# A three-stage float32 kernel on one core: attention in 64-token chunks with stacked 128-row contractions, two batches in step

**Profiler page.** The page is one execution under the profiler, slowest core; times in us unless marked ns, Lnnn a source line. Parts: engine busy times, 40 slices in busy tenths (PEclk is TensorE's granted clock), DMA queues, the critical chain, the costliest instruction groups (busy, mean ns, idle before and its releaser), DMA issues.

```text
span 680.6 us, 13476 instructions
## 1 busy us (share of the span) xinstructions
PE 666.0 (98%) x4361; PEld 556.4 (82%) x4362; DVE 283.4 (42%) x603; ACT 213.1 (31%) x500; POOL 367.3 (54%) x227
## 2 busy tenths in 40 slices
PE   7999999999999999999999999999999999999997
PEld 6767777687888888888888888888998998998996
DVE  4666666682232332331432232345364076056041
ACT  2555555502222222222122122233533334244212
POOL 3655556147459999999999996988030010000000
PEclk9999999979999999999999999999999999999999
DMA  9998887206934334444344442351121002100102
GB/s 278 327 291 251 262 250 220 54 17 205 322 140 154 128 123 149 139 152 137 124 141 138 139 154 77 98 157 44 37 68 57 16 19 75 47 1 6 58 1 79
DMA packets 59065, 87.43 MB, mean 128 GB/s; under 512 B 5440, under 2 KB 32352, under 8 KB 58912
## 3 DMA queue, kind: packets, MB, share of 16 engines
q1 hardware_dynamic: 40736, 63.69, 30.1%
q0 software_dynamic: 3440, 11.27, 5.6%
q10 hardware_dynamic: 14848, 11.90, 5.6%
HBM read 70.84 MB, written 17.84 MB: 130 GB/s over the span
## 4 chain that ended last, share of the span: by engine, by line
PE 92%; DVE 4%; ACT 2%; DMA 1%; issue 1%; SPq 0%; DVEq 0%; ACTq 0%
PE ps L839 33%; PE ps L829 22%; PE ps L765 6%; PE ps L719 4%; PE ps L733 3%; PE ps L876 3%; PE ps L836 3%; PE ps L840 2%; PE ps L751 2%; PE ps L746 2%; PE ps L827 2%; PE ps L830 2%; PE ps L857 1%; PE ps L1017 1%; PE ps L698 1%; PE ps L932 1%
## 5 line engine op out<-in xcount | busy, mean ns | idle before, releaser
L622 POOL TENSOR_TENSOR w_lo<-stage,w_hi 128x1024 f32 x48 | 115.1, 2399 | 8.0 <-POOL w_hi L620 8.0
L620 POOL TENSOR_TENSOR w_hi<-stage,zero 128x1024 f32 x48 | 92.8, 1934 | 7.3 <-issue 7.3
L829 PE MATMUL ps<-w_lo,w_hi 128*128 128x288 f32 (+1 forms) x252 | 86.0, 341 | 0.0
L839 PE MATMUL ps<-w_lo,ht_hi 128*128 x184 | 72.8, 396 | 0.0
L839 PE MATMUL ps<-w_lo,xt_hi 128*128 x184 | 72.8, 395 | 0.0
L576 POOL TENSOR_TENSOR q_blocks<-q_in,consts_sb 64x576 f32<-64x576 f32 x30 | 42.1, 1402 | 49.1 <-PE ps L751 42.9
L1429 DVE TENSOR_TENSOR xt_lo<-ps,xt_hi 128x512 fp32r<-128x512 f32 x25 | 17.3, 691 | 121.2 <-ACT xt_hi L1103 121.2
L1116 ACT CAST ht_hi<-ps 128x512 fp32r<-128x512 f32 x50 | 26.9, 591 | 124.5 <-PE ps L876 124.5
L829 PE MATMUL ps<-w_hi,w_lo 128*128 128x288 f32 (+1 forms) x189 | 64.5, 342 | 0.0
L829 PE MATMUL ps<-w_hi 128*128 128x288 f32 (+1 forms) x189 | 64.5, 341 | 0.0
L839 PE MATMUL ps<-w_hi,ht_hi 128*128 x161 | 63.7, 396 | 0.0
(11 more groups left out here) (208 smaller groups left out, 1481.0 us busy)
## 6 DMA issues: line engine op xcount, KB each, us to landing
stage<-in_w SPq DMA_DIRECT2D x64, 512.0 KB, 3.6
y_slots<-y_sb ACTq DMA_DIRECT2D x24, 256.0 KB, 2.2
q_in<-in_q_t SPq DMA_DIRECT2D x16, 288.0 KB, 4.3
k_in<-in_k_t SPq DMA_DIRECT2D x16, 288.0 KB, 5.2
v_in<-in_v_n SPq DMA_DIRECT2D x16, 288.0 KB, 5.8
x_rows<-x_sb ACTq DMA_DIRECT2D x16, 288.0 KB, 3.5
out<-out_sb SPq DMA_DIRECT2D x16, 256.0 KB, 2.0
kn_in<-in_k_n SPq DMA_DIRECT2D x16, 240.0 KB, 5.1
```

The source lines that it names most:

```text
L620: nc.gpsimd.tensor_tensor(hi, stage[:, j % HP, :], zero[:, 0:1].broadcast_to([P, PIECE]), ALU.add).then_inc(hi_done, 1)
L622: nc.gpsimd.tensor_tensor(lo, stage[:, j % HP, :], hi.bitcast(F32), ALU.subtract).then_inc(split_done, 1)
L829: nc.tensor.matmul(to, *p, start=False, stop=False)
L839: nc.tensor.matmul(to, *p, start=False, stop=False)
```

**Timings so far.**

| what | value |
|---|---|
| time, median of 3 runs | 681.91 us (681.27 to 682.77) |
| span of the profiled execution | 680.6 us |
| TensorE (PE) busy | 666.0 us, 98% |
| TensorE weight loads (PEld) busy | 556.4 us, 82% |
| VectorE (DVE) busy | 283.4 us, 42% |
| ScalarE (ACT) busy | 213.1 us, 31% |
| GpSimd (POOL) busy | 367.3 us, 54% |
| moved by DMA | 87.43 MB, mean 128 GB/s |

**Task.**

```python
# attention: q, k, v (4, 8, 576, 64)
scores = scale * np.matmul(q, k.transpose(0, 1, 3, 2))
gamma = 1.0 - 2.0 ** (-5.0 - np.arange(H))
Dmat = np.where(rel >= 0, gamma[:, None, None] ** rel, 0.0)      # causal decay, no softmax
attn = np.matmul(scores * Dmat, v)
x = attn.transpose(0, 2, 1, 3).reshape(4, 576, 512)

# mixture of experts: w1 (8, 512, 1024), w2 (8, 1024, 512); one expert a token
logits = x @ w_gate
local_gate = sigmoid(x @ w_local)
# a token takes argmax(logits), or the expert of the token before where local_gate >= 0.5
x = softmax(logits)[e] * (relu(x @ w1[e]) @ w2[e])

# gated unit: w_in (512, 1024), w_spatial (576, 576), w_out (512, 512)
h = relu(x @ w_in); u, v = halves of h
out = (u * (w_spatial @ layernorm(v) + b_spatial)) @ w_out
```

**Modification.** Attention takes chunks of 64 tokens, and two batches go through in step (a "duo": 8 duos of 9 chunks, 72 steps). The masked scores lie in the lower 64 rows under q's upper 64 rows, and the state lies above v, so that one contraction over 128 rows gives state times q plus scores times v. The state is brought forward in the same way: an identity above the scaled k, against the state above v. All matmuls of attention are 128x64 column tiles, heads (or the two chunks of a token tile) in the two column halves; the q of the scores is padded by k's zero rows. Masks and output decays are done three chunks at a time for both batches; state copies are shared by ScalarE (even heads) and VectorE (odd heads). Parts of the second halves of the two weight buffers hold attention's operands, so expert 0's weights are split (ScalarE high parts, GpSimd low parts) after attention during routing, and expert 1's in routing and the first tiles. Routing uses 128 lanes (18 columns), and VectorE makes the one-hots of six columns at once.

```diff
-CHUNK = 96
+CHUNK = 64
+LANES = 128
...
+    GRP = 3
+    NG = NC // GRP
+    DUOS = B // 2 * HP
+    GROUPS = DUOS * NG
+    TPD = 2 * S // C
+    assert NC == NG * GRP and NC % 2 == 1 and 2 * S % C == 0
+    UNITS = [(k, k + TPD // 2 + 1) for k in range(TPD // 2)] + [(TPD // 2,)]
+    NU = len(UNITS)
...
+    q_probs = place("q_probs", [P, 3, 2, 2, S], F32)
+    state_v = place("state_v", [P, 2, 2, NC, 2, DH], F32)
+    attention_end = cursor[0]
+    cursor[0] = base + 4 * W
+    k_pad = place("k_pad", [P, 2, 2, 2, S], F32)
+    x_turned = place("x_turned", [P, 2, 2, NC, CH], F32)
+    warm = x_turned[:, 0, 0, 0:P // CH, :].rearrange("p c i -> p (c i)")
+    assert cursor[0] <= base + 8 * W
+    cursor[0] = base + 12 * W
+    eye_k = place("eye_k", [P, 3, 2, NC - 1, 2, DH], F32)
...
-        score_ps = ps[0:C, 0:3, 0:2 * C]
-        out_ps = ps[:, 3:5, 0:C]
-        turn_ps = [ps[0:C, 5, 0:P + G], ps[0:C, 7, 0:P + G]]
-        state_ps = ps[:, 6, 0:DH]
+        WIDE = GRP * CH
+        score_ps = ps[:, 0:2, 0:2 * WIDE]
+        out_ps = ps[:, 2:4, 0:2 * WIDE]
+        state_ps = ps[:, 4, 0:2 * DH]
+        turn_ps = ps[:, 5:8, 0:2 * (P + G)]
...
+            for n in range(1, DUOS):
+                u, r = n % 2, n % 3
                 if n >= 2:
-                    sp.wait_ge(q_scaled, 2 * (n - 1))
+                    sp.wait_ge(scores_ready, NC * (n - 1))
+                for ab in range(2):
+                    sp.dma_start(k_pad[0:DH, u, ab, :, :], by_width(k_t, n, ab)).then_inc(k_here[u], 16)
+                if n >= 3:
+                    sp.wait_ge(out_ready, NC * (n - 2))
+                for ab in range(2):
+                    sp.dma_start(q_probs[0:DH, r, ab, :, :], by_width(q_t, n, ab)).then_inc(q_here[r], 16)
+                if n >= 3:
+                    sp.wait_ge(state_sum, (NC - 1) * (n - 2))
+                for ab in range(2):
+                    sp.dma_start(k_rows(r, ab), by_token(k_n, n, ab)[:, 0:NC - 1, :]).then_inc(kn_here[r], 16)
+                if n >= 2:
+                    sp.wait_ge(out_ready, NC * (n - 1))
+                for ab in range(2):
+                    sp.dma_start(v_rows(u, ab), by_token(v_n, n, ab)).then_inc(v_here[u], 16)
                 if n == 2:
-                    sp.wait_ge(first_q, 2)
-                    sp.wait_ge(first_k, 1)
-                sp.dma_start(q_in[:, u, :], q_t[ds(n, 1)].rearrange("a p s -> (a p) s")).then_inc(q_here[u], 16)
-                sp.wait_ge(out_ready, n * NC + NC)
-                sp.dma_start(k_in[:, hp, :], k_t[ds(n, 1)].rearrange("a p s -> (a p) s")).then_inc(k_here[hp], 16)
-                sp.wait_ge(k_scaled, n + 1)
-                sp.dma_start(kn_in[:, u, 0:NC - 1, :],
-                             k_n[ds(n, 1)].rearrange("a (c p) r -> p (a c) r", p=C)[:, 0:NC - 1, :]).then_inc(kn_here[u], 16)
-                sp.dma_start(v_in[:, hp, :, :], v_n[ds(n, 1)].rearrange("a (c p) r -> p (a c) r", p=C)).then_inc(v_here[hp], 16)
-                if n == 1:
                     sp.dma_start(consts[:, DECAYS - P:NCONST - P], consts_dram[:, DECAYS:NCONST]).then_inc(consts_in, 16)
-                if n:
-                    weights_in(*PAIRS[n - 1])
-            weights_in(*PAIRS[-1])
+            for m in range(EARLY - HP):
...
+            zero_probs(0, slice(WIDE, S))
+            zero_state(0)
+            pool.wait_ge(k_decay_in, 16)
+            pool.wait_ge(kn_first, 32)
+            for ab in range(2):
+                scale_k(0, ab, slice(0, GRP))
+            zero_probs(1, slice(0, S))
+            pool.wait_ge(kn_here[0], 32)
+            for ab in range(2):
+                scale_k(0, ab, slice(GRP, NC - 1))
+            zero_state(1)
+            zero_probs(2, slice(0, S))
             nc.gpsimd.memset(lists_tok[:, :, :], 0.0).then_inc(slots_now, 1)
+            for n in range(1, DUOS):
+                pool.wait_ge(kn_here[n % 3], 32 * (n // 3 + 1))
+                for ab in range(2):
+                    scale_k(n, ab, slice(0, NC - 1))
+            def weights_lo(m):
+                e, j = m // NP_E, m % NP_E
+                hi, lo = (w[:, e, j * PIECE:(j + 1) * PIECE] for w in (w_hi, w_lo))
+                pool.wait_ge(hi_done, m + 1)
+                nc.gpsimd.tensor_tensor(lo, stage[:, m % HP, :], hi.bitcast(F32), ALU.subtract).then_inc(split_done, 1)
+            for m in range(NP_E):
+                weights_lo(m)
...
+                if 5 <= t < 5 + 2 * NP_E and t % 2:
+                    weights_lo(NP_E + (t - 5) // 2)
...
-                pe.wait_ge(probs_ready, n * NC + c + 1)
-                nc.tensor.matmul(score_ps[:, k, :], k_in[:, hp, c * C:(c + 1) * C],
-                                 q_blocks[:, u, :, c * C:(c + 1) * C]).then_inc(scores_ready, 1)
...
+                if c % GRP == 0 and G_ >= 2:
+                    pe.wait_ge(probs_ready, 2 * (G_ - 1))
+                for ab in range(2):
+                    for h in range(2):
+                        mm = nc.tensor.matmul(score_ps[columns(h), G_ % 2, ab * WIDE + at:ab * WIDE + at + CH],
+                                              k_pad[:, u, ab, h, t], q_probs[:, r, ab, h, t])
+                mm.then_inc(scores_ready, 1)
...
+                states_in(n, c)
+                for ab in range(2):
+                    for h in range(2):
+                        mm = nc.tensor.matmul(state_ps[columns(h), ab * DH:(ab + 1) * DH], eye_k[:, r, ab, c, h, :],
+                                              state_v[:, u, ab, c, h, :])
...
-                if c:
-                    pe.wait_ge(state_ready, (NC - 1) * n + c + 2)
-                    for h, d in enumerate(heads):
-                        nc.tensor.matmul(out_ps[d, k, :], state[:, (c - 1) % 2, :],
-                                         q_blocks[:, u, h, c * C:(c + 1) * C],
...
+                        mm = nc.tensor.matmul(out_ps[columns(h), G_ % 2, ab * WIDE + at:ab * WIDE + at + CH],
+                                              state_v[:, u, ab, c, h, :], q_probs[:, r, ab, h, t])
...
+                for p, (c, ab) in enumerate(halves(tl)):
+                    mm = nc.tensor.matmul(turn_ps[columns(p), U % 3, slot * (P + G):(slot + 1) * (P + G)],
+                                          x_turned[:, n % 2, ab, c, :], ident_gate[:, n % HP, :])
...
+            for G_ in range(GROUPS):
+                n, g = G_ // NG, G_ % NG
+                for s in range(GRP):
+                    c = GRP * g + s
+                    if c < NC - 1:
+                        state_of(n, c)
+                    output(n, c)
+                    if G_ + 2 < GROUPS:
+                        scores((G_ + 2) // NG, (G_ + 2) % NG * GRP + s)
+                    if g == 0 and n:
+                        for tl in ((), (7, 3), (8, 4))[s]:
+                            turn(n - 1, tl)
+                    elif g == 1:
+                        for tl in ((), (0,), (5,))[s]:
+                            turn(n, tl)
+                    elif g == 2:
+                        for tl in ((), (1,), (6, 2))[s]:
+                            turn(n, tl)
+            for tl in (7, 3, 8, 4):
+                turn(DUOS - 1, tl)
...
+            def even_state(n, c):
+                act.wait_ge(state_sum, (NC - 1) * n + c + 1)
+                nc.scalar.mul(state_v[0:DH, n % 2, :, c + 1, 0, :], state_ps[0:DH, :].rearrange("p (a e) -> p a e", a=2),
+                              float(chunk_decay[2 * (n % HP)])).then_inc(state_even, 1)
...
+                m = len(UNITS[k])
+                nc.scalar.copy(x_sb[:, u, k::TPD // 2 + 1, :][:, 0:m, :],
+                               turn_ps[:, U % 3, 0:m * (P + G)].rearrange("p (a r) -> p a r", a=m)).then_inc(rows_copied, 1)
...
+            store_rows(DUOS - 1)
+            for m in range(NP_E):
+                weights_hi(m)
...
+            for t in range(1, 3):
+                h_of(t)
+                weights_hi(NP_E + HP + 2 * t - 2)
+                xt_hi_of(t + 1)
+                ht_hi_of(t)
+                weights_hi(NP_E + HP + 2 * t - 1)
+                store_y(t - 1)
...
+            def mask(G_, h):
+                n, g = G_ // NG, G_ % NG
+                rows = slice(h * DH, (h + 1) * DH)
+                dve.wait_ge(scores_ready, GRP * (G_ + 1))
+                nc.vector.tensor_tensor(q_probs[DH:P, n % 3, :, h, g * WIDE:(g + 1) * WIDE],
+                                        score_ps[rows, G_ % 2, :].rearrange("p (a i) -> p a i", a=2),
+                                        inside_c[rows, n % HP:n % HP + 1, :].broadcast_to([CH, 2, WIDE]),
+                                        ALU.mult).then_inc(probs_ready, 1)
...
+                nc.vector.tensor_scalar(state_v[0:DH, n % 2, :, c + 1, 1, :], state_ps[DH:P, :].rearrange("p (a e) -> p a e", a=2),
+                                        float(chunk_decay[2 * (n % HP) + 1]), None, ALU.mult).then_inc(state_odd, 1)
+            def out_decay(G_):
+                n, g = G_ // NG, G_ % NG
```

(200 more changed lines are left out.)

367 lines of the change are left out of this document (130 added, 237 removed).

**After the run.** New time over old: 1.0409, so slower.

The changed kernel takes 709.6 us (median of 4 runs, 708.98 to 711.25) beside 681.68 us for the kernel before (681.27 to 682.77): a ratio of 1.0409, 95% interval 1.0395 to 1.0423. It is slower by 28 us, where 32 us less had been forecast. The page of the profiled execution (span 709.5 us) answers to the earlier trace rows; the columns of the last lines are busy us, mean ns, idle time before and what ended it.

A forecast was written before the change was run, and what follows sets the result against it. The prediction took TensorE to bound attention before the change and the DMA queues after it. From 681.9 us it took 36 us for attention's earlier end and added 4 us lost before the first tile: 650 us, between 632 and 668.

The forecast's parts named there:

- A step falls to 0.9 to 1.26 us: Attention on TensorE: each of 72 steps takes 0.9 to 1.26 us instead of 1.33, 65 to 91 us in all.
- The DMA queues become the limit: Attention's loads: some 24.5 MB at 268 GB/s take 91 us, so attention ends at about 95 us instead of 131.
- Behind attention 4 us are lost: Attention's end to first tile: 28.5 us instead of 24.4, with expert 0's splits on GpSimd ahead of the gathers.
- The rival named for the slower side: Attention: TensorE, starved by the queues, drops to half clock; steps of 1.9 us take 137 us, about 700 us; slower 0.07.

**Why the forecast was wrong.**

The forecast was 650 us: attention ending at 95 us instead of 131, and 4 us given back behind it. Measured were 709.6 us: attention ended 4.1 us earlier, 32 us short of the forecast, and 33 us were given back, 29 us more than forecast. Both terms failed. **The main cause of the slower time is that the weight splits of experts 0 and 1, hidden under attention before, now stand in three engines' queues between routing and the first tiles. With expert 0's low parts cut to 8 columns and expert 1's weights left out, the kernel took 681.0 us, 28.6 us less than the changed kernel and the same as the kernel before (ratio 0.9986, 0.9967 to 1.0005).** These cuts take the work away and do not move it; in the kernel before, the same work ran beside attention. The second cause is that attention, whose gain was to outweigh any loss behind it, gained 4 us and not 36.

**"A step falls to 0.9 to 1.26 us": right.** The steps run at about 0.93 us at full clock, 67 us for all 72. Pairs of 64-column matmuls in the two column halves take 0.117 us.

**"The DMA queues become the limit": right in kind, wrong in size.** The estimate put 24.5 MB at the 268 GB/s that the kernel before had moved, 91 us. The bytes were about right (26.2 MB had moved when attention ended, 2.1 of them weights), the rate was not: at 206 GB/s they take 119 us, an estimate that covers 28 of the 32 us. The old rate belonged to transfers that spread over 96 or 128 partitions. The new layout puts q and k^T into the upper 64 rows and k and v into the lower 64, and from 20 to 100 us the queues moved 206 GB/s instead of 277 while they were as busy. With the same bytes of five of the eight duos (a duo is the nine chunks of a pair of heads in two batches) sent to 96 or 128 partitions, the loads by themselves ran at 274 GB/s instead of 199, a duo fell from 13.6 us to 12.1 on average, and attention ended 8.4 us earlier. The Trainium skill, page "SBUF — State Buffer", section "Door 1: The DMA port swizzle", says that partitions 0 to 63 reach only 8 of the 16 ports on the DMA side, and 64 to 127 the other 8, and puts the limit of partitions 0 to 63 at about 218 GB/s. The 199 GB/s from 84 to 88 us, with such loads alone on the queues, agree with it; a burst at the start of those loads, half a microsecond at 378 and 387 GB/s, lies above it.

**What the estimate did not have at all: attention needs the loads in time, and not only the queues busy.** With almost nothing loaded in those five duos, a duo took 8.6 to 9.9 us and attention ended 24.1 us earlier, so 15.7 us beyond the change of landing hang on the traffic. Part of it is a stop of 2.9 to 3.8 us at almost the same place of every duo, in which TensorE waits for no semaphore that the profile shows, and during which one packet of 16 KB moves on an instruction queue. These stops came to 10.4 us between 58 and 97 us, to 7.5 us with the wider landing, and to 1.9 us with almost no loads. The reading that TensorE's code waits behind queued data fits: the new attention goes through 27 matmul records a step of 0.93 us, the old one through 15 in 1.33 us, and the old one had no such stop in that stretch under a load of 255 GB/s. It is not shown. Other packets of 16 KB moved between the stops and held nothing up, as did the four that the kernel before took from 58 to 97 us. Each stop also fell into the store of the turned rows, which ran beside the loads; with almost no loads the same stores ran, and stops of only 0.45 and 1.45 us were left, so the store alone does not make them. The Trainium skill, page "Runtime: NRT & Kernel Launch", section "Instruction fetch mechanics", says that code comes in blocks of 16 KiB through a DMA queue of its own and that the cost of crossing a block is mostly hidden; the size agrees with the packet seen here, and the stops, if they are this, are not hidden. Another part may be the clock: TensorE, waiting again and again, was granted 0.50 of full speed from 17.7 to 29 us and 0.89 on average from 29 to 127 us, where the kernel before had full speed. The early spell cost little: in an execution with the same attention and 0.85 there, attention ended 1.8 us earlier.

**"Behind attention 4 us are lost": the step that made the kernel slower; 33 us were lost.** It took GpSimd's eight subtractions, which make expert 0's low parts in 19 us, for work that only the gathers wait for, and gave expert 1's pieces no cost. Three things were missed, the last two of them to be read from program order:

- Many of VectorE's small routing instructions, above all those with two operands in SBUF, do not run beside a GpSimd subtraction; they end when it ends. Seven of them took 1.2 to 2.4 us instead of 0.2 to 0.3 (one of the same kind, r_less, kept its 0.30 us where it began at 135.00 us, about the end of one subtraction), and routing took 28.6 us instead of 16.4. With the subtractions cut to 8 columns it took 13.7 us, so without this hold-up the new 128-lane routing is 2.7 us shorter than the old. The Trainium skill, page "SBUF — State Buffer", section "Who interferes with whom", says that a VectorE instruction with two SBUF inputs contends with a GpSimd instruction that reads SBUF and that the later one fully blocks; the trace agrees for r_code, which ended with the subtraction, and for the reduction with one input beside it, which kept its 0.30 us. That r_need and r_tiles, with one input, took 2.06 and 2.29 us shows that one input is no safeguard here.
- ScalarE copies expert 1's pieces 12 to 15 inside tiles 1 and 2, ahead of the copies that TensorE needs. Piece 12 is asked for behind the token lists in SyncE's queue, and ScalarE stood 11.15 us for it. TensorE waited 7.0 us, and the first tile's output came 37.8 us behind the token table instead of 28.0.
- GpSimd's other eight subtractions stand between the gathers, so the splits of expert 2 began at 224.4 us instead of 195.8, and its first tile waited 8.9 us. Without expert 1's pieces both delays went: 21.5 us.

**The rival named for the slower side was a half clock all through attention, about 700 us** (its own terms, 137 us of steps in place of 95, give 692). The clock did fall, to 0.84 on average over attention, but leaving out the splits behind attention took away all 28.6 us while attention's clock was 0.89 and its end 1.8 us earlier. The time came out slower by another way.

What stays open: how the 15.7 us divide between the time of the transfers themselves, the stops, the order in which loads wait for buffers, and the clock.

**What to carry to other kernels.**

- A transfer rate read from a trace belongs to the partitions that it filled. When a new layout stacks operands in halves of 64 partitions, take the rate from a row that lands that way, or, as an estimate from this case, plan for about three quarters (199 of 274 GB/s here).
- Work that is hidden under a long stage is not free to move. Before moving it, list for each engine what stands behind it in program order, and ask for each short instruction of another engine whether it can run beside it at all; here eight subtractions of 2.4 us cost 12 us in routing alone.
- A cut in an experiment needs a stand-in, and the stand-in takes an engine too: here a zeroing held one addition up by 4 us in one run and the first tile by 6.7 us in another, and only the marks along the timeline told it from the effect that was looked for.

**What the runs showed of the hardware beyond that.**

- Loads into 64-partition halves, alone on the queues, ran at 199 GB/s over 4 us, the same bytes into 128 partitions at 274 GB/s over 5 us.
- Between 58 and 108 us TensorE stopped for 2.9 to 3.8 us at almost one place of the unrolled code in each duo while the queues carried its loads and the store of rows, with one 16 KB packet of an instruction queue in the stop; with the loads into 128 partitions for 1.9 to 3.2 us, and with almost no loads it stopped twice, for 0.45 and 1.45 us.
- A scan over 8 columns and a shift on 8 integers took 2.3 us on VectorE beside a GpSimd subtraction of 2.39 us, and 0.17 to 0.18 us without it.
